# Retention scores in 64x64 tiles, their place in TensorE's order, and the angle's clamp on GpSimd

## The diff under test

The scores are computed in tiles of 64 keys by 64 or 128 queries, with 64 output rows each. The quarter of later keys against earlier queries is no longer computed, except for the first chunk. In odd heads the two halves of a chunk's tokens are swapped in the rows of keys and values, so that the two halves of a head go to different output rows than those of its neighbour; the constants follow. In TensorE's list, from chunk 3 on, the scores of the next chunk stand right behind the carried output, and keys by values right behind the output from the scores. VectorE's list then has the state after the weighing, and an input buffer is free after the later of the two last users. The clamp of the angle's fraction goes from VectorE's list to GpSimd's.

```diff
+EARLY = 3
...
+        def chunk_used(eng, g):
+
+            b, c = g // NC, g % NC
+            if c == NC - 1 or 0 < g < EARLY:
+                eng.wait_ge(y_ready, g + 1)
+            else:
+                eng.wait_ge(kv_ready, b * (NC - 1) + c + 1)
...
                 if g >= NQ:
-                    sp.wait_ge(y_ready, g - NQ + 1)
-                if g == NQ:
-                    sp.wait_ge(kv_ready, 1)
+                    chunk_used(sp, g - NQ)
...
+            def bound_angle(g):
+                t = turn[:, g % 2, :]
+                pool.wait_ge(frac_ready, g + 1)
+                pool.tensor_scalar(t, t, 0.5, -0.5, ALU.min, ALU.max).then_inc(angle_ready, 1)
...
-            for g in range(NG):
+            for g in range(NG + 2):
                 if g + 1 < NG:
                     decay_keys(g + 1)
-                carry_state(g)
+                if g < NG:
+                    carry_state(g)
+                if g >= 2:
+                    bound_angle(g - 2)
...
-                dve.wait_ge(frac_ready, g + 1)
-                dve.tensor_scalar(t, t, 0.5, -0.5, ALU.min, ALU.max).then_inc(angle_ready, 1)
...
-                if g < NG:
+                if g < EARLY:
                     advance_state(g)
                     finish_x(g)
-                if g + 1 < NG:
                     weigh(g + 1)
-                if g < NG:
+                    x_low(g)
+                elif g < NG:
+                    finish_x(g)
+                    if g + 1 < NG:
+                        weigh(g + 1)
+                    advance_state(g)
                     x_low(g)
...
                 for i in range(4):
-                    for r in range(2):
-                        rows = slice(r * HP, (r + 1) * HP)
-                        mm = pe.matmul(ps[:, BK_SCORE + r, i * P:(i + 1) * P],
-                                       qkv_in[rows, g % NQ, DM + i * P:DM + (i + 1) * P],
-                                       qkv_in[rows, g % NQ, i * P:(i + 1) * P], start=True, stop=True)
-                mm.then_inc(score_ready, 1)
+                    for half in (1, 0):
+
+                        late = half ^ i % 2
+                        keys = DM + i * P + late * HP
+
+                        since = i * P + (HP if late and g else 0)
+                        for r in range(2):
+                            rows = slice(r * HP, (r + 1) * HP)
+                            mm = pe.matmul(ps[half * HP:(half + 1) * HP, BK_SCORE + r, since:(i + 1) * P],
+                                           qkv_in[rows, g % NQ, keys:keys + HP],
+                                           qkv_in[rows, g % NQ, since:(i + 1) * P], start=True, stop=True,
+                                           skip_group_check=True)
+
+                        if i == 3:
+                            mm.then_inc(score_ready, 1)
...
-            for g in range(NG):
-                if g and g % NC < NC - 1:
-                    keys_values(g)
-                outputs(g)
-                if g == 0:
-                    keys_values(0)
+            outputs_within(0)
+            keys_values(0)
+            scores(1)
+            for g in range(1, EARLY):
+                keys_values(g)
+                outputs_carried(g)
+                outputs_within(g)
                 if g == 1:
                     keep_warm(3, P)
                     theta(0)
-                if g + 1 < NG:
-                    scores(g + 1)
+                scores(g + 1)
                 if g >= 2:
                     turn_x(g - 2)
                     theta(g - 1)
+            for g in range(EARLY, NG):
+                outputs_carried(g)
+                if g + 1 < NG:
+                    scores(g + 1)
+                outputs_within(g)
+                if g % NC < NC - 1:
+                    keys_values(g)
+                turn_x(g - 2)
+                theta(g - 1)
```

More of the change, by code:

```diff
@@ L97 @@
 C_TRI = 0
-C_SCORE = C_TRI + P
+C_SCORE = C_TRI + 2 * P
 C_KEY = C_SCORE + H
@@ L209, in bank @@
             return ps[:, n, :]
-        triangle = cst[:, C_TRI:C_SCORE].unsqueeze(1).to_broadcast([P, H, P])
-        score_decay = cst[:, C_SCORE:C_KEY].unsqueeze(2).to_broadcast([P, H, P])
+        triangles = cst[:, C_TRI:C_SCORE].rearrange("p (c t) -> p c t", c=2).unsqueeze(1).to_broadcast([P, H // 2, 2, P])
+        score_decay = cst[:, C_SCORE:C_KEY].rearrange("p (m c) -> p m c", c=2).unsqueeze(3).to_broadcast([P, H // 2, 2, P])
         key_decay = cst[:, C_KEY:C_CARRY].unsqueeze(2).to_broadcast([P, H, D])
@@ L602, in _ @@
                     pool.dma_start(raw[:, 0, :], tok[1], max_dma_last_dim=QC * 2, accum_op=ALU.add).then_inc(w12_in0, 16)
-                elif g == 10:
+                elif g == 11:
                     pool.wait_ge(w12_in0, 16)
@@ L720, in _ @@
                 if g >= NG - 2 and g < NG + 1:
-                    act.wait_ge(y_ready, g)
+                    chunk_used(act, g - 1)
                     z_high(g - (NG - 2))
@@ L890, in weigh @@
             def weigh(g):
-                dve.wait_ge(score_ready, g + 1)
+                dve.wait_ge(score_ready, 2 * (g + 1))
                 dve.tensor_tensor(prob[:, :, :], ps[:, BK_SCORE:BK_SCORE + 2, :], causal[:, :, :],
@@ L988, in _ @@
             dve.wait_ge(const_in, 16)
-            dve.tensor_tensor(causal[:, :, :].rearrange("p r (h t) -> p (r h) t", t=P), triangle, score_decay,
+            dve.tensor_tensor(causal[:, :, :].rearrange("p r (m c t) -> p (r m) c t", m=2, c=2), triangles, score_decay,
                               ALU.mult).then_inc(causal_ready, 1)
@@ L1277, in keys_values, with outputs_carried @@
                 mm.then_inc(kv_ready, 1)
-            def outputs(g):
+            def outputs_carried(g):
                 b, c = g // NC, g % NC
@@ L1292, in outputs, with outputs_within @@
                                       skip_group_check=True)
+            def outputs_within(g):
+                c = g % NC
                 pe.wait_ge(prob_ready, g + 1)
@@ L1505, in _constants @@
     c = np.zeros((P, N_CONST), np.float64)
-    c[:, C_TRI:C_SCORE] = np.triu(np.ones((P, P)))
-    c[:, C_SCORE:C_KEY] = gamma[None, :] ** -(at[:, None] + 1.0)
-    c[:, C_KEY:C_CARRY] = gamma[None, :] ** (P - 1.0 - at[:, None])
+    for swapped in range(2):
+        token = (at + swapped * HP) % P
+        first = C_TRI + swapped * P
+        c[:, first:first + P] = token[:, None] <= at[None, :]
+        odd = np.arange(swapped, H, 2)
+        c[:, C_SCORE + odd] = gamma[None, odd] ** -(token[:, None] + 1.0)
+        c[:, C_KEY + odd] = gamma[None, odd] ** (P - 1.0 - token[:, None])
     c[:, C_QUARTER:C_IDENT] = np.pi / 2, -np.pi / 2
@@ L1533, in rows @@
     def rows(a):
-        return a.reshape(B, H, NC, P, D).transpose(0, 2, 3, 1, 4).reshape(NG, P, DM)
+        a = a.reshape(B, H, NC, P, D).transpose(0, 2, 3, 1, 4)
+        odd = _np.concatenate([a[:, :, HP:, 1::2], a[:, :, :HP, 1::2]], axis=2)
+        return _np.stack([a[:, :, :, 0::2], odd], axis=4).reshape(NG, P, DM)
     def by_rows(w):
```

## What the kernel has to compute

```python
# retention
state = gamma * state + outer(k[t], v[t])            # for each t, per head
y[t] = scale * q[t] @ state
# second layer, x is y with the heads side by side
theta = x @ w_theta
zr, zi = x * cos(theta), x * sin(theta)
y = w_tok_r @ zr + w_tok_i @ zi                      # over tokens
u = x + y
x = u + relu(u @ w_ch)
```

## Where the time went without the edit

| what | value |
|---|---|
| time, median of 3 runs (lowest to highest) | 424.37 us (424.37 to 424.43) |
| span of the profiled execution | 422.8 us |
| device time of the profiled execution | not listed apart; the three timed runs lie within 0.06 us |
| TensorE matmul (PE) busy | 418.0 us (99%) |
| TensorE weight load (PEld) busy | 397.3 us (94%) |
| VectorE (DVE) busy | 304.6 us (72%) |
| ScalarE (ACT) busy | 179.2 us (42%) |
| GpSimd (POOL) busy | 114.9 us (27%) |
| TensorE's granted clock | 9 tenths or more of full speed in all 40 slices |
| chain of work that ended last | PE 98%, DVE 1% |
| TensorE's waits in the first 110 us | 1.5 us for the first memset, 0.3 us for the first weighed scores |

### Its profile

One profiled execution on the slowest core, in us unless ns is written; L12 is line 12 of the kernel. 1 busy time (PEld: TensorE's weight loads), 2 busy tenths in 40 slices (PEclk: granted clock), 3 DMA queues, 4 the chain that ended last, 5 costly groups with the idle time before them and its releaser, 6 DMA issues.

```text
span 422.8 us, 7070 instructions
## 1 busy us (share of the span) xinstructions
PE 418.0 (99%) x2836; PEld 397.3 (94%) x2836; DVE 304.6 (72%) x428; ACT 179.2 (42%) x273; POOL 114.9 (27%) x107
## 2 busy tenths in 40 slices
PE   8999999999999999999999999999999999999997
PEld 5787887899999999999988999999999999999997
DVE  2899997879999998234432895566546899999941
ACT  1355653664445546311221358134236733355500
POOL 2323240000210002999270008199360100000000
PEclk9999999999999999999999999999999999999999
DMA  7975788620395111101100330001022975520121
GB/s 301 422 251 199 298 207 219 113 63 38 113 191 188 57 51 56 46 0 51 50 20 31 149 150 1 2 0 51 0 76 77 348 175 125 100 74 19 57 81 69
DMA packets 12479, 47.78 MB, mean 113 GB/s; under 512 B 1184, under 2 KB 3360, under 8 KB 10656
## 3 DMA queue, kind: packets, MB, share of 16 engines
q1 hardware_dynamic: 9488, 33.03, 21.0%
q0 software_dynamic: 2816, 14.16, 14.7%
q10 hardware_dynamic: 144, 0.14, 0.1%
HBM read 41.04 MB, written 6.29 MB: 112 GB/s over the span
## 4 chain that ended last, share of the span: by engine, by line
PE 98%; DVE 1%; issue 0%; DVEq 0%
PE ps L1242 86%; PE ps L1259 3%; PE ps L1299 3%; PE ps L1313 2%; PE ps L1394 1%; PE ps L1248 1%; PE ps L1273 1%; PE ps L1289 1%; DVE prob L892 1%; DVE res L911 0%; DVE total L1177 0%; DVE idle L987 0%; DVE state L902 0%; DVEq L899 0%; DVEq L891 0%
## 5 line engine op out<-in xcount | busy, mean ns | idle before, releaser
L1242 PE MATMUL ps<-tw,zs 128*128 128x384 f32 x504 | 88.1, 335 | 0.0
L1242 PEld LDWEIGHTS ps<-tw,zs 128*128 128x128 f32 x504 | 87.3, 188 | 0.1
L1242 PE MATMUL ps<-h_ops_c,w_even 128*128 128x384 f32 x288 | 50.6, 334 | 0.0
L1242 PEld LDWEIGHTS ps<-h_ops_c,w_even 128*128 128x128 f32 x288 | 50.0, 188 | 0.0
L1242 PE MATMUL ps<-u_a,w 128*128 128x384 f32 x210 | 39.9, 334 | 0.0
L1242 PE MATMUL ps<-u_b,w 128*128 128x384 f32 x210 | 39.9, 334 | 0.0
L696 ACT ACTIVATE zs<-z 128x768 fp32r<-128x768 f32 x28 | 23.7, 846 | 37.1 <-PE ps L1242 37.1
L1242 PEld LDWEIGHTS ps<-u_a,w 128*128 128x128 f32 x210 | 36.7, 188 | 0.0
L1242 PEld LDWEIGHTS ps<-u_b,w 128*128 128x128 f32 x210 | 36.7, 188 | 0.0
L1242 PE MATMUL ps<-ut,w_sq 128*128 128x384 f32 x192 | 35.5, 338 | 0.0
L1242 PEld LDWEIGHTS ps<-ut,w_sq 128*128 128x128 f32 x192 | 33.0, 188 | 0.0
(11 more groups left out here) (142 smaller groups left out, 784.7 us busy)
## 6 DMA issues: line engine op xcount, KB each, us to landing
qkv_in<-qkv SPq DMA_DIRECT2D x11, 1024.0 KB, 7.1
raw<-tok POOLq DMA_DIRECT2D x7, 1152.0 KB, 8.8
stage<-weights SPq DMA_DIRECT2D x11, 512.0 KB, 3.3
w_raw<-ch POOLq DMA_DIRECT2D x6, 768.0 KB, 7.0
cols_out<-res SPq DMA_DIRECT2D x2, 1536.0 KB, 5.2
total<-cols_out SPq DMA_DIRECT2D x4, 768.0 KB, 11.0
cols_out<-total SPq DMA_DIRECT2D x16, 192.0 KB, 1.8
raw<-tok SPq DMA_DIRECT2D x6, 384.0 KB, 7.2
```

The source lines that it names most:

```text
L1242: mm = pe.matmul(dst, left(l), right(r), start=first and n == 0, stop=last and n == 2, skip_group_check=True)
```

## On the chip

New time over old: 0.9903, so faster.

The changed kernel takes 420.27 us (median of 4 runs, 420.20 to 420.36) against 424.37 us before (424.31 to 424.43). The ratio is 0.9903, 95% interval 0.9889 to 0.9917: faster by 4.1 us, inside the range and 1.0 us better than the likeliest case.

What follows compares the result with a forecast made beforehand. The prediction took TensorE to bound the kernel where the change acts. From 424.4 us it took off 2.2 us for tile shapes and 1.1 us for scores and added 0.2 us of waits: 421.3 us, between 419.6 and 423.0.

Steps and rivals of the forecast that it cites:

- the likeliest case: Whole kernel: 421.3 us, between 419.6 and 423.0; chance 0.86 of being faster by over 0.2%.
- the first term: TensorE's list from chunk 3 on: 13 fewer changes of tile shape at 0.17 us each, a gain of 2.2 us.
- the second: Score blocks in 11 chunks: leaving out the masked quarter gains 1.1 us, half of a possible 2.3 us.
- That TensorE bounds it: Where the change acts, TensorE is busy throughout at full clock, so what its list loses, the end loses.
- Thirteen changes of shape: From chunk 3 on: two changes fewer in six chunks, one fewer in chunk 5, 0.17 us each, 2.2 us.
- I take half: Score blocks: 2.3 us gained if 64-column instructions take half of 0.026 us, nothing if that is a floor; 1.1 us taken.
- Eleven chunks of scores: Scores need 0.64 us instead of 0.85 us in each of 11 chunks, 2.3 us if half-column instructions take half the time.
- VectorE as the next to bind: VectorE, busy 6.74 of 7.00 us, loses the 0.55 us clamp; a few tenths may return as waits, 0.2 us taken.
- The slower end: The 32 score instructions start no faster than every 0.04 us, 5 us more in 11 chunks, about 427 us; slower: chance 0.06.

## Afterwards

### Why the prediction was right, and where its sum was off

**The main cause.** TensorE sets the time of the retention loop: it is busy in all of the 59.66 us before and all of the 55.52 us after, at the full granted clock, and every block that got shorter moved the end. Eight score blocks shortened by 0.28 us each give 2.2 us; 13 changes of tile shape left out give 1.9 us. Together that is the 4.14 us by which the loop is shorter, and the 4.1 us of the result. Undoing either half alone shows it: with the old order and the new tiles the kernel took 422.28 us and the loop 1.9 us longer, with the old 64x128 score tiles and the new order 423.31 us and the loop 3.0 us longer. The two overlap, since state products and scores have one shape only with the new tiles.

The forecast's sum was a gain of 3.1 us: 2.2 us for the shapes, 1.1 us for the scores, 0.2 us lost again in waits. What came was 1.9, 2.2 and nothing, 4.1 us. That the total lay only 1.0 us off owes a little to luck: the first term was 0.3 us too high, which hid part of the 1.1 us by which the second was too low.

**That TensorE bounds it: right.** Behind pass 2 of the loop it had no idle time before or after, and the 337.7 us behind the loop did not change.

**Thirteen changes of shape at 0.17 us, 2.2 us: right, a little high.** The pause ahead of a block of another shape was read from the trace as 0.17 us. A kernel that only moved the product of keys and values between the transposes and theta, two changes more a pass and no work more, had passes of 6.45 instead of 6.11 us, 0.17 us a change. Joined to its neighbour a block gained 0.14 to 0.16 us, and the order as a whole 1.9 us. The Trainium skill's "TensorEngine Tiling (Array Packing)", under Key Properties, says that changing the tiling mode drains the engine; the traces agree and put 0.17 us on it.

**The scores, "I take half", 1.1 us: the term that was mis-sized; it measured 2.2 us.** The estimate stood between two cases: an instruction with half the columns takes half the time, or none starts faster than every 0.026 us. The first is true. With the quarter computed again in the same tiles, the same 32 instructions took 0.20 us more a chunk, 1.6 us over the loop, and the kernel 422.06 us. An instruction of 64 columns thus costs about 0.20/16 = 0.0125 us less than one of 128. The other 0.07 to 0.08 us a chunk is in no term of the prediction: it set the old block at 0.85 us, but that block ran 1.10 us from start to start, 0.17 us of it the pause, and its loads alone took 0.97 us. The same work in 64x64 tiles took 1.03 us, without the quarter 0.83 us. The Trainium skill's "TensorEngine Tiling (Array Packing)", under Instruction Overhead, gives each matmul an overhead of some 60 cycles, 25 ns at 2.4 GHz as an estimate from that page. It does not say how that counts when matmuls go to several tiles in turn. Were it the least spacing of any two of them, 32 would take at least 0.80 us (an estimate), and halving columns could have saved 0.07 us at most. The runs show it is not that here: 32 instructions took (1.27 - 0.17) - 16 x 0.027 = 0.67 us beside the state products, 0.021 us each, where 0.027 us is that of 128 columns by the run with the full quarter ((1.47 - 0.17)/48).

**Eleven chunks of scores: three of them gave nothing in the loop's 4.14 us.** The scores of chunks 1 to 3 are shorter too, but the passes up to there wait for inputs. In the changed kernel the decay of chunk 2's keys waited for its transfer until 16.10 us, the carried state stood behind it in GpSimd's list, the state behind that in VectorE's, and TensorE's keys by values of chunk 2 then waited 0.40 us and the output from the scores 0.35 us. From the first theta to the second it took 8.13 us instead of 7.91 us. The first theta began at 14.17 us instead of 14.63 us, but in the other traces with the new tiles anywhere from 14.19 to 14.73 us and in that with the old tiles at 14.37 us, so the 0.46 us can't be put down to the change.

**VectorE as the next to bind, a few tenths as waits: right about the danger, and the move of the clamp was what kept it away.** From pass 3 on TensorE waited for nothing, so the 0.2 us were not paid there. The forecast treated the clamp as 0.55 us (read from a round in which it, too, ran beside GpSimd) that only leave an engine with little room. With the clamp alone put back the kernel took 422.71 us against 420.28 us for the changed kernel on the same chip: 2.4 of the 4.2 us of gain lost. In three passes VectorE then ran 6.53 us a round without idle time against TensorE's 6.11 us, since the clamp took up to 1.10 us beside GpSimd's decay of the keys, not 0.43 us: 1.3 us. With a clamp of 0.43 us the same round would be 5.9 us, an estimate from these rows, and so shorter than TensorE's. The other part came through a transfer that landed 1.0 us too late for the last chunk's scores. At its old pace of 6.68 us a pass, with the clamp on VectorE, TensorE waited for neither. The Trainium skill's "GPSIMD Engine Reference", under Specifications, says of the SBUF interfaces that GpSimd shares them with VectorE, and that VectorE's instructions in a two-port mode or with two SBUF inputs contend; the stretched clamps agree with contention. The clamp has one SBUF input, so by that page it would be in a two-port mode, which no run here shows.

**The slower end (instructions every 0.04 us, about 427 us) did not come about**: scores start every 0.021 us on average.

**What stays open.** Why the input transfer of the last chunk took 5.7 us in one trace and 11.4 us in another was not tested. It is not the issue time alone, since issued at 59.97 us it took 7.1 us and at 60.01 us 11.1 us. The traces do show an order. It goes by whether GpSimd's instruction that issues a transfer of the token weights, 1.26 us long, was still running when SyncE issued the input:

| kernel | GpSimd's instruction ended, us | input issued, us | took, us |
|---|---|---|---|
| changed | 58.88 | 57.67 | 5.7 |
| changed, second trace | 58.88 | 57.66 | 8.1 |
| full quarter | 59.33 | 58.68 | 5.9 |
| old order, new tiles | 59.76 | 58.75 | 5.8 |
| old tiles, new order | 60.41 | 59.97 | 7.1 |
| before | 55.57 | 59.81 | 9.3 |
| keys by values behind the transposes | 59.84 | 60.01 | 11.1 |
| clamp back | 57.88 | 58.61 | 11.4 |

In the last three it had ended, and these are the three slowest. With the clamp back both sides moved: GpSimd's list no longer holds the clamp ahead of that instruction, which began 1.0 us earlier, and the input was issued 0.9 us later. That is an order in eight traces and not a cause shown; how much of the 2.4 us would stay without the late transfer is open too, though none of that kernel's six executions was below 422.06 us.

### What to carry to other kernels

Where TensorE is busy without a gap and works in several tile shapes, list the order of the shapes in a pass and put blocks of one shape side by side: each change left out was worth 0.14 to 0.17 us here, in each of the pairs of blocks that were tried. Small matmuls in four 64x64 tiles went by their columns down to 64, so a masked quarter is worth cutting even at twice the number of instructions. And when the bound engine gets faster, add up the next engine's round from its timeline, with its instructions as they are beside GpSimd and not at their shortest: moving an off-path instruction of 0.43 us was worth 2.4 of the 4.2 us of gain, 1.3 us of it through VectorE's round. Look too at what the next engine's list lets go of and when, such as the issue of a transfer.

### What the runs showed of the hardware that was not expected

- The clamp, a VectorE instruction with one input and one output in SBUF, took 0.43 us with GpSimd quiet and 1.03 to 1.10 us beside a GpSimd product of 1.03 to 1.04 us. The subtraction for x_lo, with both inputs in SBUF, took 0.68 us as a rule and 1.62 us beside two GpSimd instructions. Instructions that read PSUM, like the weighing (1.21 to 1.23 us), kept their times. In these rows the instruction that began first kept its time and the other ended late: the three clamps began 0.23 to 0.29 us after the product, and all eight clamps that overlapped it in the two traces with the clamp on VectorE, before and with it put back, ended 0.28 to 0.30 us after it did. Where GpSimd's instruction for the carried state began 0.15 us after such a subtraction, the subtraction kept its 0.68 us and GpSimd's took 0.99 instead of 0.61 us.
- Sixteen score instructions of 64 columns instead of 128 saved 0.20 us in 64x64 tiles. In 64x128 tiles the same full scores took 1.10 us, in 64x64 tiles 1.03 us with twice the instructions.
- The same transfer of 1 MB took 5.7 to 8.1 us in the five traces in which GpSimd's instruction for another transfer was still running at its issue, and 9.3 to 11.4 us in the three in which that had ended.
